# Turning q and k of each attention head once, and the cluster marks by themselves

### What does this kernel compute?

```python
q_assign = np.argmax(np.einsum('bhsd,hcd->bhsc', q_n, c_n), axis=-1)
k_assign = np.argmax(np.einsum('bhsd,hcd->bhsc', k_n, c_n), axis=-1)
mask = q_assign[:, :, :, None] == k_assign[:, :, None, :]
scores = scale * np.matmul(q, k.transpose(0, 1, 3, 2))
scores = np.where(mask, scores, -1000000000.0)
scores = scores - np.max(scores, axis=-1, keepdims=True)
attn = np.exp(scores)
attn = attn / (np.sum(attn, axis=-1, keepdims=True) + 1e-09)
return np.matmul(attn, v).astype(np.float32)
```

### Which lines change?

q is loaded once, beside k; the marks get columns of their own (64 apart) that are zeroed once. The bank's uses QA, QB, KA, KB fall away; in their place stand OHA and OHB, which turn the marks alone (128x80), half a head each. ScalarE copies the turned q and k out of the bank into one `qkT` per head of a pair, as before, and the marks out of OHA and OHB. GpSimd makes all four high parts from `qkT`, over the whole head; VectorE makes the two low parts from `qkT`, over the whole head, behind the copies of slots 2 and 3 (8 and 9). The first scores of the next head stand at the start of slots 4 and 10.

```diff
-        T1A, T1B, CL, QA, QB, KA, KB = range(7)
-        HEADUSES = 7
+        T1A, T1B, CL, OHA, OHB = range(5)
+        HEADUSES = 5
...
             return ((this_head(T1B), this_head(CL)),
-                    (None, this_head(QA)),
-                    (this_head(QB), this_head(KA)),
-                    (this_head(KB), None),
+                    (None, this_head(OHA)),
+                    (this_head(OHB), None),
+                    (None, None),
                     (turn_last(0), turn_last(1)),
...
-                for at, src in ((0, q_pd), (AUG, q_pd), (AUG + D, k_pd)):
+                for at, src in ((0, q_pd), (D, k_pd)):
...
-            def double_high(h, head):
-                pool.wait_ge(s_top, 4 * head + 2)
-                zero = zeros[0:D, 0:1].to_broadcast([D, S])
-                pool.tensor_tensor(q_hl[h][0:D, :], q_top[h][0:D, :].bitcast(F32), zero, ALU.add).then_inc(s_dup, 1)
-                pool.wait_ge(s_dup, 2 * head + 1)
-                pool.wait_ge(s_top, 4 * head + 4)
-                pool.tensor_tensor(k_lh[h][D:P, :], k_top[h][0:D, :].bitcast(F32), zero, ALU.add).then_inc(s_dup, 1)
-                pool.wait_ge(s_dup, 2 * head + 2)
+            def high_parts(h, head, turned):
+                pool.wait_ge(s_mfree, turned + 1)
+                scale = q_scale[0:D, :].to_broadcast([D, S])
+                zero = zeros[D:P, 0:1].to_broadcast([D, S])
+                qT, kT = qkT[h][0:D, :], qkT[h][D:P, :]
+                pool.tensor_tensor(q_top[h][0:D, :], qT, scale, ALU.mult).then_inc(s_dup, 1)
+                pool.wait_ge(s_dup, 4 * head + 1)
+                pool.tensor_tensor(k_lh[h][D:P, :], kT, zero, ALU.add).then_inc(s_dup, 1)
+                pool.wait_ge(s_dup, 4 * head + 2)
+                pool.tensor_tensor(k_top[h][0:D, :], kT, zero, ALU.add).then_inc(s_dup, 1)
+                pool.wait_ge(s_dup, 4 * head + 3)
+                pool.tensor_tensor(q_hl[h][0:D, :], qT, scale, ALU.mult).then_inc(s_dup, 1)
+                pool.wait_ge(s_dup, 4 * head + 4)
...
-                            a = 0 if what in (QA, QB) else AUG + D
-                            mm = pe.transpose(bank[0:AUG, t * P:(t + 1) * P], qk[h][:, tile, a:a + AUG], ident)
+                            mm = pe.transpose(bank[0:MARKS, t * P:(t + 1) * P],
+                                              qk[h][:, tile, 2 * D:2 * D + MARKS], ident)
...
+            def head_ready(head, marked):
+                pe.wait_ge(s_dup, 4 * head + 4)
+                pe.wait_ge(s_low, 2 * head + 2)
+                pe.wait_ge(s_top, 2 * head + 2)
+                pe.wait_ge(s_mfree, marked + 1)
...
                     pe.wait_ge(s_probs, SLOTS * u + i + 1)
-                    if more_scores(u, i + 2) and not late(i):
+                    if more_scores(u, i + 2):
+                        if first_of_head(i + 2):
+                            h = (i + 2) // QT % 2
+                            head_ready(2 * u + (1 if h else 2), marked_at(u, h))
                         scores(i + 2)
                     misc_use(m1)
...
-                    if more_scores(u, i + 2) and late(i):
-                        pe.wait_ge(s_mfree, around(u, i - 1)[0][0][-1] + 1)
-                        pe.wait_ge(s_dup, 4 * u + (4 if i + 2 == QT else 6))
-                        scores(i + 2)
...
-                        act.copy(qkT[:, at], bank[:, 0:HALF]).then_inc(s_mfree, 1)
-                    elif what in (QA, QB):
-                        act.activation(q_top[h][:, at], bank[0:AUG, 0:HALF], ACT.Copy,
-                                       scale=q_scale[0:AUG, :]).then_inc(s_top, 1)
+                        if what == T1A and not (isinstance(head, int) and head < 2):
+                            act.wait_ge(s_dup, 4 * head - 4)
+                            act.wait_ge(s_low, 2 * head - 2)
+                        act.copy(qkT[h][:, at], bank[:, 0:HALF]).then_inc(s_mfree, 1)
                     else:
-                        act.copy(k_top[h][:, at], bank[0:AUG, 0:HALF]).then_inc(s_top, 1)
+                        act.activation(q_top[h][D:AUG, at], bank[0:C, 0:HALF], ACT.Copy, scale=MASK).then_inc(s_top, 1)
+                        act.copy(k_top[h][D:AUG, at], bank[K_MARK:MARKS, 0:HALF]).then_inc(s_mfree, 1)
...
-            def qk_low(h, head, what, bank):
-                dve.wait_ge(s_top, 4 * head + what - QA + 1)
...
+            def q_low(h, head):
+                dve.wait_ge(s_dup, 4 * head + 1)
+                dve.scalar_tensor_tensor(q_hl[h][D:P, :], qkT[h][0:D, :], SCALE, q_top[h][0:D, :].bitcast(F32),
+                                         ALU.mult, ALU.subtract).then_inc(s_low, 1)
+
+            def k_low(h, head):
+                dve.wait_ge(s_dup, 4 * head + 2)
+                dve.tensor_tensor(k_lh[h][0:D, :], qkT[h][D:P, :], k_lh[h][D:P, :].bitcast(F32),
+                                  ALU.subtract).then_inc(s_low, 1)
...
+                    if i in (2, 3) or i in (QT + 2, QT + 3) and more_scores(u, SLOTS):
+                        to = 1 if i < QT else 0
+                        (q_low if i % QT == 2 else k_low)(to, 2 * u + 2 - to)
```

More of the change, by code:

```diff
@@ L83, in cluster_attention_moe_ffn @@
     AUG = D + C
+    K_MARK = 64
+    MARKS = K_MARK + C
     TURNED = D + 2 * E
@@ L182, in cluster_attention_moe_ffn @@
         attn = ExitStack()
-        qk = [sb(f"qk{h}", [P, QT, 2 * AUG + D], at=attn) for h in range(2)]
+        qk = [sb(f"qk{h}", [P, QT, 2 * D + MARKS], at=attn) for h in range(2)]
         vals = [sb(f"vals{h}", [P, QT, D], at=attn) for h in range(2)]
         v_rows = [sb(f"v_rows{h}", [P, QT, D], at=attn) for h in range(2)]
-        qkT = sb("qkT", [P, S], at=attn)
+        qkT = [sb(f"qkT{h}", [P, S], at=attn) for h in range(2)]
         q_top = [sb(f"q_top{h}", [AUG, S], F32R, at=attn) for h in range(2)]
@@ L253, in cluster_attention_moe_ffn @@
         s_ptd = sem("probsT_copied_by_dve")
-        s_top = sem("qkT_high_ready")
-        s_dup = sem("qkT_high_doubled")
+        s_top = sem("q_marks_ready")
+        s_dup = sem("qkT_high_parts_ready")
+        s_low = sem("qkT_low_parts_ready")
         s_vsp = sem("v_rows_ready")
@@ L323, in use_bank @@
             return ps[:, 7 - number, :] if isinstance(number, int) and number < HEADUSES else misc
-        T1A, T1B, CL, QA, QB, KA, KB = range(7)
-        HEADUSES = 7
-        TURN = 7
+        T1A, T1B, CL, OHA, OHB = range(5)
+        HEADUSES = 5
+        TURN = 5
         PROLOGUE = HEADUSES + 1
@@ L363, in slot_uses @@
                     (next_head(T1B), next_head(CL)),
-                    (None, next_head(QA)),
-                    (next_head(QB), next_head(KA)),
-                    (next_head(KB), None),
+                    (None, next_head(OHA)),
+                    (next_head(OHB), None),
+                    (None, None),
                     (turn(0), turn(1)),
@@ L408, in more_scores, with first_of_head, turned_at, marked_at @@
             return i < SLOTS or not (isinstance(u, int) and u == PAIRS - 1)
-        def late(i):
-            return i + 2 in (QT, SLOTS)
+        def first_of_head(i):
+            return i in (QT, SLOTS)
+        def turned_at(u, h):
+            return around(u, QT * (1 - h))[0][0][-1]
+        def marked_at(u, h):
+            return around(u, QT * (1 - h) + 2)[0][0][-1]
         def xp_bank(half):
@@ L479, in next_pair @@
                 load_v(0, 2 * u + 2)
-                sp.wait_ge(s_mfull, PROLOGUE + 6 if first else USES * u + (PROLOGUE + FIRST_USES - USES + 6))
+                sp.wait_ge(s_mfull, PROLOGUE + 4 if first else USES * u + (PROLOGUE + FIRST_USES - USES + 4))
                 load_qk(1, 2 * u + 3)
@@ L538, in _ @@
         def _(pool):
+            for h in range(2):
+                pool.memset(qk[h][:, :, 2 * D:2 * D + MARKS], 0.0).then_inc(s_zero, 1)
             pool.memset(zeros[:], 0.0).then_inc(s_zero, 1)
-            pool.wait_ge(s_zero, 1)
+            pool.wait_ge(s_zero, 3)
             pool.wait_ge(s_consts, 16)
@@ L575, in add_logits @@
                     pool.tensor_tensor(dst, dst, gl_head[:, half], ALU.add).then_inc(s_gladd, 1)
-            double_high(0, 0)
+            pool.wait_ge(s_fold, 1)
+            high_parts(0, 0, T1B)
             copy_v(0, 0, 0)
             def pair(u, last):
-                double_high(1, 2 * u + 1)
+                high_parts(1, 2 * u + 1, turned_at(u, 1))
                 copy_v(1, 2 * u + 1, u)
@@ L585, in pair @@
                 if not last:
-                    double_high(0, 2 * u + 2)
+                    high_parts(0, 2 * u + 2, turned_at(u, 0))
                     copy_v(0, 2 * u + 2, u + 1)
@@ L654, in misc_use @@
                     if bank is not misc and what == T1A:
-                        pe.wait_ge(s_qk[h], 3 * 16)
+                        pe.wait_ge(s_qk[h], 2 * 16)
                     elif bank is not misc and what == CL:
@@ L661, in misc_use @@
                         if what == T1A:
```

(53 more changed lines are left out.)

### Where does the old version spend its time?

How to read it: one execution, slowest core, us unless ns; L and a number is a source line. 1 busy time by engine, 2 the same in 40 slices (tenths; PEclk the granted TensorE clock), 3 DMA queues, 4 the chain that set the end, 5 groups by cost and what they waited for, 6 DMA issues and landing times.

```text
span 990.1 us, 17530 instructions
## 1 busy us (share of the span) xinstructions
PE 903.2 (91%) x5873; PEld 762.9 (77%) x5873; DVE 578.6 (58%) x945; ACT 458.9 (46%) x809; POOL 146.5 (15%) x160
## 2 busy tenths in 40 slices
PE   4999999999999817999999999999993999999998
PEld 4666666666666507898898989999882899999997
DVE  3676767666776484866767667676765423223322
ACT  3565555656565423755646565574654112011111
POOL 2122111221122001101111020111001211011000
PEclk9999999999999957999999999999997899999999
DMA  6113111131110046986868678686765120121000
GB/s 134 33 33 72 48 40 48 39 72 48 32 48 1 28 138 220 337 281 229 296 227 277 239 251 278 230 301 218 240 241 180 44 64 20 44 64 42 21 23 21
DMA packets 132205, 128.76 MB, mean 130 GB/s; under 512 B 58064, under 2 KB 103248, under 8 KB 132176
## 3 DMA queue, kind: packets, MB, share of 16 engines
q1 hardware_dynamic: 125488, 105.84, 34.0%
q0 software_dynamic: 6688, 22.55, 7.0%
HBM read 113.95 MB, written 14.42 MB: 130 GB/s over the span
## 4 chain that ended last, share of the span: by engine, by line
PE 78%; DVE 12%; issue 3%; ACT 3%; DMA 2%; POOL 1%; SPq 0%; DVEq 0%; ACTq 0%; POOLq 0%
PE ps L792 17%; PE ps L794 17%; PE ps L793 17%; PE ps L706 7%; PE ps L734 5%; PE ps L680 3%; PE ps L669 2%; PE ps L689 2%; PE ps L696 2%; PE ps L698 2%; DVE negmax L1244 2%; PE ps L666 1%; DVE w_lo L1389 1%; PE ps L785 1%; DVE q_hl L1190 1%
## 5 line engine op out<-in xcount | busy, mean ns | idle before, releaser
L1389 DVE TENSOR_TENSOR w_lo<-raw,w_hi 128x1024 fp32r<-128x1024 f32 x152 | 182.2, 1223 | 73.3 <-ACT w_hi L1021 72.9
L1021 ACT CAST w_hi<-raw 128x1024 fp32r<-128x1024 f32 x152 | 155.6, 1051 | 49.8 <-PE ps L794 49.8
L792 PE MATMUL ps<-xT_hi,ffn_w_hi 128*128 128x256 f32 x432 | 123.9, 287 | 3.5 <-DVE xT_lo L1489 1.8
L793 PE MATMUL ps<-xT_lo,ffn_w_hi 128*128 128x256 f32 x432 | 123.4, 286 | 0.0
L794 PE MATMUL ps<-xT_hi,ffn_w_lo 128*128 128x256 f32 x432 | 123.4, 286 | 0.0
L1244 DVE TENSOR_REDUCE negmax<-ps 128x1 f32<-128x768 f32 x96 | 91.5, 954 | 38.4 <-PE ps L698 37.9
L792 PE MATMUL ps<-xT_hi,w_hi 128*128 128x256 f32 x384 | 110.0, 286 | 1.9 <-DVE xT_lo L1397 1.9
L794 PE MATMUL ps<-xT_hi,w_lo 128*128 128x256 f32 x384 | 109.9, 286 | 0.0
L793 PE MATMUL ps<-xT_lo,w_hi 128*128 128x256 f32 x384 | 109.8, 286 | 0.0
L792 PE MATMUL ps<-w_hi,hT_hi 128*128 128x512 f32 x248 | 98.9, 399 | 2.7 <-DVE hT_lo L1447 2.7
L967 ACT ACTIVATE probs<-ps,negmax 128x768 f32<-128x768 f32 x96 | 87.0, 906 | 28.3 <-DVE negmax L1244 27.9
(11 more groups left out here) (173 smaller groups left out, 1635.7 us busy)
## 6 DMA issues: line engine op xcount, KB each, us to landing
raw<-in_moe_w SPq DMA_DIRECT2D x152, 512.0 KB, 4.5
qk<-in_q SPq DMA_DIRECT2D x32, 192.0 KB, 2.9
expert_out<-y_sb POOLq DMA_DIRECT2D x12, 512.0 KB, 3.5
f_raw<-in_ffn_w SPq DMA_DIRECT2D x3, 1536.0 KB, 10.4
qk<-in_k SPq DMA_DIRECT2D x16, 192.0 KB, 3.1
vals<-in_v SPq DMA_DIRECT2D x16, 192.0 KB, 2.9
x<-x_pair SPq DMA_DIRECT2D x8, 384.0 KB, 3.0
out<-y_sb SPq DMA_DIRECT2D x6, 512.0 KB, 2.8
```

The source lines that it names most:

```text
L792: pe.matmul(dst, a_hi, b_hi, start=first, stop=False)
L793: pe.matmul(dst, a_hi, b_lo, start=False, stop=False)
L1021: act.copy(w_part(0, c), raw[:, c, :]).then_inc(s_split_a, 1)
L1389: dve.tensor_tensor(w_part(1, c), raw[:, c, :], w_part(0, c).bitcast(F32), ALU.subtract).then_inc(s_split_d, 1)
```

### How long did it take before?

| | us |
|---|---|
| time, median of 3 runs | 990.56 (989.95 to 993.25) |
| the profiled execution's own time | 992.15 |
| its span in the trace | 990.1 |
| TensorE busy | 903.2 (91%) |
| VectorE busy | 578.6 (58%) |
| ScalarE busy | 458.9 (46%) |
| GpSimd busy | 146.5 (15%) |

### What did the forecast say?

The prediction took TensorE, with hardly a gap at about 20.1 us a head, to bound the attention loop. From 990.6 us it took 3 us for 15 heads and 2.5 us for the first head: about 985 us, range 973 to 991.

### Faster or slower?

Slower: a run takes 2.8% more time than it did.

The changed kernel takes 1018.63 us (median of 4 runs, 1016.24 to 1018.83) beside 990.25 us before: ratio 1.0277, 95% interval 1.0249 to 1.0306. It is 28 us slower. The profiled execution's span is 1016.8 us (990.1 before), and the difference lies in the attention: it ends near 372 us where it ended near 344 us, and the rest is about as long as before (645 us now, 646 us before). From one product with the centroids to the next, a mean over 11 heads, a head takes 22.00 us (90.00 to 331.99) where it took 20.15 us (85.61 to 307.28): 15 prepared heads at 1.85 us more make 27.8 us.

The account below looks back on a forecast made before the run.

Parts of the forecast that it names:

- what GpSimd's new passes do to VectorE's operations: Attention loop: no term given; GpSimd's four passes were priced only in the first head, from about 11 us to near 17.
- the wait of the second group of mark transposes for ScalarE's two copies would shrink by little: Each head's second marks group: two copies from 150.21, at most 0.58 us each, end near 151.3; wait shrinks only 0.15 us.
- the scores at the start of the fifth slot would wait about 1.1 us for the low part of k: Next head's scores: low part, behind maximum (0.95 us) and copy (0.55 us), comes near 156.7, about 1.1 us after TensorE's work.
- 0.2 us a head would stay, of 1.3 us won: Attention loop: of 1.3 us from removed groups and waits, about 0.2 us a head stay; 15 heads, 3 us.
- The forecast's own terms: Per head: two of four turned-half transpose groups go, about 0.3 us each; waits before transposes go (0.45 us) or shrink (0.15 us).
- the first head would gain 2.5 us: First head's scores: GpSimd's second copy ended at 19.72; new GpSimd passes and ScalarE copies end near 17, about 2.5 us earlier.
- The strongest way to the other side: VectorE's two whole-width passes 0.4 us late per head: 15 heads lose 6 us instead of winning 3; 994 us; slower 0.10.

### Why was the prediction wrong?

The main cause of the 28 us: GpSimd now makes four passes over a head (1.46 us each, one behind the other) from the moment the second turned half has been copied, and in that time VectorE makes the cluster marks. Two of the mark operations read both inputs from SBUF and wait for the end of the pass that is running: the product with the table of ranks (`crank`) went from 0.36 to 1.07 us on average, the marks of q from 0.26 to 1.02 us. TensorE waits 0.6 or 1.9 us for the marks, and behind most of the longer waits it runs 3 to 4 us at half its clock. With one input of these operations in PSUM and the passes unchanged, the kernel took 987.6 us, 31 us less; with four such passes alone put into the kernel before, that one took 1024.0 us instead of 992.4.

- **The step that failed: what GpSimd's new passes do to VectorE's operations was put at nothing.** The forecast counted from ScalarE's first copy of the marks at its place in the old trace (150.21 us), as if the marks came when they came before. It priced the GpSimd passes for the first head alone, and only by when they end, not by what else runs beside them. In the kernel before, GpSimd's two passes waited for the second transposes and so ran behind the marks; reading from `qkT` put them in front. In the place of nothing the runs showed 1.3 us a head of waiting for the marks and, in part of the heads, 1.2 to 1.6 us of the clock.
- **That the wait of the second group of mark transposes for ScalarE's two copies would shrink by little: right.** It is 0.36 us, where a wait of 0.59 us was; the forecast had 0.15 us less, and by its two copies of 0.58 us it should have had 0.10. The copies of the marks alone took 0.48 and 0.47 us.
- **That the scores at the start of the fifth slot would wait about 1.1 us for the low part of k: right.** The trace has 1.2 us, behind a maximum, a copy and a low part of 0.96, 0.55 and 0.95 us.
- **That 0.2 us a head would stay, of 1.3 us won: right where the collision is taken away.** The forecast's own terms (two groups at 0.3 us, waits of 0.45 and 0.15 us) make 1.2 us and not 1.3. With the marks' operands in PSUM a head takes 19.88 us against 20.15 us before, 0.27 us less with 1.1 us waited for k, so that 1.4 us are won. That kernel is 4.8 us faster than before (987.6 against 992.4), where 5.5 us was forecast for the change.
- **That the first head would gain 2.5 us: too much.** The first row maximum comes 0.94 us earlier, and 0.57 us of that was there already at the product with the centroids. The two low parts, each now with both inputs in SBUF, ran beside GpSimd's last pass and its copy of v and took 2.10 and 1.65 us instead of 0.95 each: the same step failed here.
- **The strongest way to the other side** was sought in VectorE's two whole-width passes being late by 0.4 us, at 994 us. The sum does not come out: 0.4 us in 15 heads is 6 us, and with the 3 us won a loss of 3 us, about 991 us. From 60 us on those passes were on time (0.95 us each); it was the small operations ahead of them that came late.

The Trainium skill has the rule, in "SBUF — State Buffer", section "Who interferes with whom": a VectorE instruction with two SBUF inputs contends with a GpSimd instruction that reads SBUF, the ports that the two share are an exclusive lock, and the order of issue decides which of the two is blocked. This case's traces agree: the operations that started while a pass ran ended 0.1 to 0.2 us behind its end (1.67 and 1.02 us), those with one input in PSUM kept their 0.36 and 0.25 us, and where `crank` came first, 0.13 us ahead of the pass, it kept its 0.36 us and the pass took 1.55 us instead of 1.46.

What the wait and the half clock cost can be told apart in the changed kernel's trace. A head with the wait of 0.6 us took 20.65 us. One head with the wait of 1.9 us kept the full clock and took 21.89 us: 1.2 us for the longer wait. Six others with the same waits, in which the granted clock fell to 0.50, took 23.1 to 23.5 us: another 1.2 to 1.6 us for the clock. Why it did not fall in that one head is not shown.

### What carries over to other kernels?

Before work is moved to GpSimd, list the VectorE operations that will run beside it and have both inputs in SBUF, above all short ones in a chain that something waits for: each can cost nearly a whole GpSimd pass (here up to 1.3 us of 1.46). See whether one input can stay in a PSUM bank that VectorE holds at that moment anyway; here that alone was worth 31 us. When a forecast gain shows as a loss, compare the duration of unchanged instructions first: the two that took three and four times as long pointed to the cause before any run.

### What did the runs show of the hardware?

- The blocking is by instruction and by who starts first, and it has two sides: `crank` 0.36 or 1.67 us, a GpSimd pass 1.46 or 1.55 us, the copy of v (128x384) on GpSimd 1.00 us when alone and 1.56 us when a low part starts ahead of it.
- Hundredths of a microsecond decide who is blocked. In the changed kernel `crank` started 0.01 to 0.03 us behind the start of a pass in one head (23.1 to 23.5 us, but for the one of 21.89 us) and 0.10 to 0.13 us ahead of it in the next (20.7 us), in turn over the middle of the attention. The waits do not make this alternation: with the marks' operands in PSUM, where TensorE does not wait for the marks, the same heads alternate by the same 0.02 and 0.10 us.
- The clock's price was not that of one wait. With the marks waited for 1.9 us and the low part of k 1.2 us, the granted clock from 60 to 300 us was 0.96; with the low part of k made one slot earlier, the same wait for the marks and 0.3 us for the low part, it was 0.99. From 60 us on it fell behind seven of eight long waits there, and behind two of eight here. Taking away the shorter wait so gave 21 us where its own time was 13.5 us (0.9 us in 15 heads).
